# Plain fp32 products for two small score blocks, and a new order of casts, masks and first loads, in a fused attention and expert kernel

## The edit

Blocks 0 and 1 of each pair (RAW = 2) are scored with one product of the plain fp32 inputs, from two tiles of their own (qf, kf) with DMAs of their own, in place of three products of halves; the halves of q now hold seven blocks. At the start, the gates' broadcast is issued ahead of the second pair's loads, one half of it from ScalarE's queue, and the second pair's q from SyncE's queue behind them. A square root of one column is taken early on ScalarE. ScalarE casts fills 2 and 3 ahead of the exponential of block 8. TensorE adds block 1's mask right after its product, and VectorE takes block 1's minimum right after block 0's, ahead of the low parts of fills 2 and 3.

```diff
+    CASTS_FIRST = 5
+    RAW = 2
...
-        qh = sb("qh", [P, 2, NB, P], F32R, actx)
-        ql = sb("ql", [P, 2, NB, P], F32R, actx)
+        qf = sb("qf", [P, 2, RAW, P], F32, actx)
+        kf = sb("kf", [P, 2, RAW * D], F32, actx)
+        qh = sb("qh", [P, 2, NB - RAW, P], F32R, actx)
+        ql = sb("ql", [P, 2, NB - RAW, P], F32R, actx)
...
-                sp.dma_start(qraw[:], q[p]).then_inc(q_in, 16)
+                sp.dma_start(qraw[:], q[p, :, RAW:NB, :]).then_inc(q_in, 16)
+            def load_first(p):
+                if p >= 2:
+                    sp.wait_ge(scored, NB * (p - 2) + RAW)
+                sp.dma_start(kf[:, p % 2, :], k[p, :, 0:RAW * D]).then_inc(first_in[p % 2], 16)
+                sp.dma_start(qf[:, p % 2], q[p, :, 0:RAW, :]).then_inc(first_in[p % 2], 16)
...
-                for h in range(2):
+                for h in range(2 if p else 1):
                     sp.dma_start(c8[h * D:(h + 1) * D, p % 2, :],
...
             sp.dma_start(fr, f_h).then_inc(f_in, 16)
+            load_first(0)
             load_k(0)
             load_q(0)
...
             sp.dma_start(cum_d, fc).then_inc(cum_out, 16)
-            load_k(1)
             sp.wait_ge(cum_out, 16)
             load_c(0)
+            load_k(1)
             load_v(0)
+            sp.dma_start(xst[:].rearrange("p a c -> p (a c)")[:, 0:(NB - RAW) * P],
+                         q[1, :, RAW:NB, :].rearrange("p i r -> p (i r)")).then_inc(q1_in, 16)
+            load_first(1)
             load_c(1)
...
                 if i == 5 and p < PAIRS - 2:
+                    load_first(p + 2)
...
-            split_qk(1)
+            split_k(1)
             split_v(0)
+            split_q(1)
...
             nc.scalar.activation(fl, fr, ACT.Ln).then_inc(log_ok, 1)
+            nc.scalar.activation(rsum[0:HEADS, 0, 0:1], fr[:, 0:1], ACT.Sqrt)
             act.wait_ge(k_in, 16)
             nc.scalar.copy(kh[:, 0, :], kraw[:]).then_inc(k_h, 1)
-            act.dma_start(xst[:].rearrange("p a c -> p (a c)"), q[1].rearrange("p i r -> p (i r)")).then_inc(q1_in, 16)
             act.wait_ge(q_in, 16)
             nc.scalar.copy(qh[:, 0], qraw[:]).then_inc(q_h, 1)
+            act.wait_ge(cum_out, 16)
+            act.dma_start(c8[D:P, 0, :], cum_d[1:2, :].to_broadcast([D, S])).then_inc(c_in[0], 16)
...
             for n in range(-AHEAD, STEPS + 1):
-                if 0 <= n + 2 < STEPS:
+                p, i = tile_of(n - 1)
+                if i != CASTS_FIRST and 0 <= n + 2 < STEPS:
                     exp(n + 2)
-                p, i = tile_of(n - 1)
                 if 0 <= n - 1 < STEPS:
                     for k in fills_of(i):
                         high(p, k)
+                if i == CASTS_FIRST and 0 <= n + 2 < STEPS:
+                    exp(n + 2)
...
             for n in range(-AHEAD, STEPS + TAIL):
-                if 0 <= n + 3 < STEPS:
+                m = tile_of(n + 3)[1]
+                if m != 1 and 0 <= n + 3 < STEPS:
                     masked(n + 3)
+                if m == 0 and 0 <= n + 4 < STEPS:
+                    masked(n + 4)
...
-            MASK_LATER = (1, 4)
+            MASK_LATER = (4,)
...
                 if i == 0:
+                    pe.wait_ge(first_in[p % 2], 32 * (p // 2 + 1))
+                if i == RAW:
                     pe.wait_ge(k_l, p + 1)
                     pe.wait_ge(q_l, p + 1)
...
-                if i < NB - 1:
+                if i < RAW:
+                    nc.tensor.matmul(psum[:, bank, 0:w], qf[:, p % 2, i, :], kf[:, p % 2, 0:w], start=True, stop=False)
+                elif i < NB - 1:
```

More of the change, by code:

```diff
@@ L190, in attention_moe_kernel @@
         actx = ExitStack()
-        qh = sb("qh", [P, 2, NB, P], F32R, actx)
-        ql = sb("ql", [P, 2, NB, P], F32R, actx)
+        qf = sb("qf", [P, 2, RAW, P], F32, actx)
+        kf = sb("kf", [P, 2, RAW * D], F32, actx)
+        qh = sb("qh", [P, 2, NB - RAW, P], F32R, actx)
+        ql = sb("ql", [P, 2, NB - RAW, P], F32R, actx)
         kh = sb("kh", [P, 2, S], F32R, actx)
         kl = sb("kl", [P, 2, S], F32R, actx)
-        qraw = sb("qraw", [P, NB, P], F32, actx)
+        qraw = sb("qraw", [P, NB - RAW, P], F32, actx)
         kraw = sb("kraw", [P, S], F32, actx)
@@ L269, in attention_moe_kernel @@
         c_in = [sem(f"c_in{n}") for n in range(2)]
+        first_in = [sem(f"first_in{n}") for n in range(2)]
         w_in_s = sem("w_in_s"); wo_in_s = sem("wo_in_s")
@@ L579, in _, with split_k @@
                                     pattern=[[-1, P]], channel_multiplier=1).then_inc(const_step, 1)
-            def split_qk(p):
+            def split_k(p):
                 par = p % 2
@@ L592, in split_qk, with split_q @@
                                         ALU.subtract).then_inc(k_l, 1)
-                raw = xst[:].rearrange("p a c -> p (a c)").rearrange("p (i r) -> p i r", r=P) if p == 1 else qraw[:]
+            def split_q(p):
+                par = p % 2
+                raw = qraw[:]
+                if p == 1:
+                    raw = xst[:].rearrange("p a c -> p (a c)")[:, 0:(NB - RAW) * P].rearrange("p (i r) -> p i r", r=P)
                 if p == 1:
@@ L642, in _ @@
             x.then_inc(counts_ok, 1)
-            split_qk(2)
+            split_k(2)
+            split_q(2)
             split_v(1)
@@ L667, in _ @@
                 if p >= 3:
-                    split_qk(p)
+                    split_k(p)
+                    split_q(p)
                 split_v(p)
@@ L1391, in score @@
                 passes = ((qh, kh), (qh, kl), (ql, kh))
-                if i < NB - 1:
+                if i < RAW:
+                    nc.tensor.matmul(psum[:, bank, 0:w], qf[:, p % 2, i, :], kf[:, p % 2, 0:w], start=True, stop=False)
+                elif i < NB - 1:
                     for a, (q_, k_) in enumerate(passes):
-                        nc.tensor.matmul(psum[:, bank, 0:w], q_[:, p % 2, i, :], k_[:, p % 2, 0:w],
+                        nc.tensor.matmul(psum[:, bank, 0:w], q_[:, p % 2, i - RAW, :], k_[:, p % 2, 0:w],
                                          start=a == 0, stop=False)
@@ L1398, in score @@
                         for a, (q_, k_) in enumerate(passes):
-                            nc.tensor.matmul(psum[:, bank + j, 0:w // 2], q_[:, p % 2, i, :],
+                            nc.tensor.matmul(psum[:, bank + j, 0:w // 2], q_[:, p % 2, i - RAW, :],
                                              k_[:, p % 2, j * (w // 2):(j + 1) * (w // 2)],
```

## What the kernel has to compute

```python
# attention: 4 batches x 8 heads, S = 576, D = 64  ->  16 pairs of heads
scores = q @ k.T / sqrt(D)
cum = cumsum(log(clip(f, 1e-4, 1)), axis=-1)
scores = where(causal, -1e9, scores + cum[:, None] - cum[None, :])
attn = exp(scores - max); attn /= sum(attn) + 1e-9
x = attn @ v                                  # 2304 tokens x 512
# dense block, 512 -> 2048 -> 512
h = x @ w_in
g = where(h >= 1, h, where(h <= -1, 0, (h + 1)**2 / 4))
y = g @ w_out
# router and experts, 8 of 512 -> 1024 -> 512
e = argmax(normalised(y) @ normalised(emb).T / tau)
out = gate * (relu(y @ w1[e]) @ w2[e])        # fp32 throughout
```

## Baseline

| what | value |
|---|---|
| median of 3 runs | 860.91 us (859.67 to 863.25) |
| the profiled execution | 863.97 us, its span 861.8 us |
| TensorE busy, share of the span | 839.3 us, 97% |
| VectorE, ScalarE, GpSimd busy | 418.9, 398.5, 363.4 us |
| one pair of heads in the loop (67.39 to 79.74 us, the same copy of L1091 twice) | 12.35 us |
| TensorE busy in 76 to 90 us of the span | 13.15 of 14 us |
| TensorE busy in 12 to 24 us, granted clock | 9.70 of 12 us, 0.86 |
| broadcast c<-cum_d at the start (chain of waits) | from 9.31 us, 3.51 us |

### Its profile

The page is one execution under the profiler, slowest core; times in us unless marked ns, Lnnn a source line. Parts: engine busy times, 40 slices in busy tenths (PEclk is TensorE's granted clock), DMA queues, the critical chain, the costliest instruction groups (busy, mean ns, idle before and its releaser), DMA issues.

```text
span 861.8 us, 13820 instructions
## 1 busy us (share of the span) xinstructions
PE 839.3 (97%) x5050; PEld 785.3 (91%) x5051; DVE 418.9 (49%) x1002; ACT 398.5 (46%) x915; POOL 363.4 (42%) x366
## 2 busy tenths in 40 slices
PE   7899999999999999999999999999999999999996
PEld 5788888888999999999999999999998998998985
DVE  5778888887654544444545445455535210211201
ACT  5677787777665534534444544443332111111221
POOL 6666788885665311102201111074411492010285
PEclk9999999999999999999999999999999999999998
DMA  6467788883200211021021022342223354213041
GB/s 203 151 204 236 234 259 265 256 257 98 56 1 1 90 39 56 31 96 36 24 101 56 29 101 65 113 141 65 66 97 99 109 170 136 67 55 123 24 137 42
DMA packets 66334, 94.58 MB, mean 110 GB/s; under 512 B 6662, under 2 KB 42502, under 8 KB 66256
## 3 DMA queue, kind: packets, MB, share of 16 engines
q1 hardware_dynamic: 58016, 78.84, 30.0%
q10 hardware_dynamic: 6480, 10.03, 3.3%
q0 software_dynamic: 1760, 4.72, 1.5%
HBM read 69.82 MB, written 24.27 MB: 109 GB/s over the span
## 4 chain that ended last, share of the span: by engine, by line
PE 80%; DVE 8%; ACT 6%; issue 5%; DMA 1%; POOL 0%; SPq 0%; DVEq 0%; POOLq 0%; ACTq 0%
PE psum L1467 24%; PE psum L1468 24%; PE psum L1469 24%; DVE pr L1063 3%; ACT pth L828 3%; ACT pr L818 2%; DVE ptl L1085 2%; PE psum L1421 2%; PE psum L1394 2%; PE psum L1438 1%; DVE rden L1069 1%; PE psum L1550 1%; DVE xl L1106 1%; PE psum L1534 0%; PE psum L1535 0%
## 5 line engine op out<-in xcount | busy, mean ns | idle before, releaser
L1467 PE MATMUL psum<-xh,winh 128*128 128x384 f32 x384 | 129.1, 336 | 0.0
L1467 PE MATMUL psum<-gh,wouth 128*128 128x384 f32 x384 | 128.3, 334 | 0.2 <-issue 0.2
L1469 PE MATMUL psum<-xh,winl 128*128 128x384 f32 x384 | 128.4, 334 | 0.0
L1468 PE MATMUL psum<-xl,winh 128*128 128x384 f32 x384 | 128.4, 334 | 0.0
L1469 PE MATMUL psum<-gh,woutl 128*128 128x384 f32 x384 | 128.3, 334 | 0.0
L1468 PE MATMUL psum<-gl,wouth 128*128 128x384 f32 x384 | 128.3, 334 | 0.0
L852 ACT ACTIVATE hpos<-psum,minus 128x384 f32<-128x384 f32 x96 | 55.9, 583 | 141.4 <-DVE hclip L1111 141.1
L1116 DVE TENSOR_TENSOR g<-hpos,hsq 128x384 f32<-128x384 f32 x96 | 65.6, 683 | 109.2 <-ACT hsq L854 109.2
L818 ACT ACTIVATE pr<-pr,mmin 128x64 f32<-128x64 f32 (+2 forms) x144 | 81.5, 566 | 47.8 <-DVE mmin L1063 47.7
L649 POOL TENSOR_TENSOR xst<-xst 128x384 f32<-128x384 f32 x24 | 24.6, 1025 | 176.5 <-DMA xst<-rinv_d 176.3
L1217 DVE SCALAR_TENSOR_TENSOR hl<-psum,hh 128x384 fp32r<-128x384 f32 x48 | 26.7, 557 | 139.5 <-ACT hh L905 139.5
(11 more groups left out here) (230 smaller groups left out, 1900.6 us busy)
## 6 DMA issues: line engine op xcount, KB each, us to landing
praw<-moe_w SPq DMA_DIRECT2D x48, 256.0 KB, 2.7
qraw<-q SPq DMA_DIRECT2D x15, 576.0 KB, 5.5
vraw<-vk SPq DMA_DIRECT2D x16, 320.0 KB, 3.1
xh<-yh_d SPq DMA_DIRECT2D x20, 256.0 KB, 4.1
xl<-yl_d SPq DMA_DIRECT2D x20, 256.0 KB, 4.6
kraw<-k SPq DMA_DIRECT2D x16, 288.0 KB, 4.4
c<-cum_d SPq DMA_DIRECT2D x32, 144.0 KB, 4.1
xa_d<-xo SPq DMA_DIRECT2D x16, 288.0 KB, 3.7
```

The costliest lines, as they stand in the source:

```text
L1467: nc.tensor.matmul(psum_at, ah, bh, start=start, stop=False)
L1468: nc.tensor.matmul(psum_at, ah, bl, start=False, stop=False)
L1469: return nc.tensor.matmul(psum_at, al, bh, start=False, stop=stop)
```

## Expected

TensorE was taken as nearly the limit in the first 200 us; 3.2 + 1.6 + 1.5 = 6.3 us takes 860.9 to about 854.6 us, between 849 and 859.5; faster by over 0.5% 0.65, within 0.5% 0.29, slower 0.06.

## Timing with the edit

The kernel now needs 0.65% less time.

The changed kernel takes 856.84 us (median of 9 runs, 856.2 to 858.31) against 863.14 us (9 runs, 859.67 to 864.41) for the kernel before on the same chip: a ratio of 0.9935, 95% interval 0.9918 to 0.9953, or 5.6 us of 863; the two medians lie 6.3 us apart. Measured again beside the kernel before, the ratio was 0.9942 (0.9921 to 0.9963). The two traces lie 7.3 us apart, more than the ratio says, because the profiled execution of before (863.97 us) was one of its longer ones; that of after took 856.74 us.

What follows compares the result with a forecast made beforehand.

Steps and rivals of the forecast that it cites:

- 3.2 us from the fp32 products: Blocks 0 and 1 in the loop: one plain fp32 product each saves 0.2 us per pair, 3.2 us over 16 pairs.
- 1.6 us from the orders of casts and minimum in the loop: In the loop, casts of fills 2 and 3 first and block 1's early minimum: 0.1 us per pair, 1.6 us in all.
- 1.5 us at the start: TensorE's 1.50 us wait for the first minimum shrinks by about 1 us; half clock behind it may give 0.5 us more.
- The saving of TensorE reaches the end undiminished: First 200 us: TensorE is nearly the limit, so a microsecond saved per pair reaches the end in full.
- The price of a fp32 product: Blocks 0 and 1: two passes of 0.11 to 0.13 us, about 0.24 us per block against 0.34 us for three products.
- Casts of fills 2 and 3 first win 0.1 to 0.2 us in the loop: ScalarE in the loop: casts started after block 8's 0.78 us exponential, their transposes ready only about 0.2 us sooner.
- The 0.5 us for half clock behind that wait: Start, behind the first minimum's wait: the half clock (384-column passes of 0.53 us) may shorten, 0.5 us more.
- GpSimd's smaller split is off the path: GpSimd has 2 of 9 blocks less to split, taken to be off the path; no gain counted.
- The other side: ScalarE idles for the transposes, runs block 8's exponential late; next casts 0.5 us later per pair, about 866 us; slower: 0.06.

## Looking back

### Why the prediction held in the sum and missed in its parts

The forecast was 854.6 us, in a range of 849 to 859.5, as 3.2 us from the fp32 products, 1.6 us from the orders of casts and minimum in the loop, and 1.5 us at the start, together 6.3 us. Measured were 856.84 us and a ratio of 0.9935, 5.6 us. The sum is near, and its parts are the wrong ones: the traces, 7.3 us apart, put 5.1 us into the first 43 us and 2.3 us into the loop, where 1.5 and 4.8 us were forecast; of the 5.6 us between the kernels' runs the loop's 2.3 us leave some 3.3 us to the start. That a loop forecast at twice its size and a start at less than half add up to the measured time is luck.

**Main cause.** Most of the gain is a start with fewer stalls of TensorE and less half clock. Before, in its one trace, TensorE idled 1.50 us for the first minimum and, in the second pair, 1.17 us behind casts that stood in the queue behind block 8's exponential and 1.89 us behind VectorE's sum of the denominators, and ran at half clock behind the first and the last of them (0.76 in 13 to 20 us, 0.72 in 26 to 32 us). After, it idled 1.10 us for the first minimum and 0.20 and 0.19 us in the second pair, with one stretch at half clock (0.77 in 13 to 20 us), and VectorE's copy into rturn in the second pair started at 37.6 us instead of 42.7. A second trace of the changed kernel has 0.57 us for the minimum, then 0.91, 0.89 and 0.34 us, again one stretch (0.72 in 20 to 26 us), and the copy at 38.6 us. The clock of all runs points the same way: the mean granted clock over a whole execution is 0.995 in the median of the runs before and 0.997 after. No single part does it. The fp32 products alone in the kernel before gave 0.09%, the two orders alone 0.25%, products and orders 0.46%, products and new first loads 0.42%, everything 0.65%; everything but the products was no faster than before (1.002).

**"The saving of TensorE reaches the end undiminished": wrong.** The forecast took 0.2 us per pair for the two blocks scored with one fp32 product and, over 16 pairs, the full 3.2 us. The saving on TensorE was right: block 0 and the way to the transposes behind it shrank from 0.32 to 0.22 us, and block 1 by as much. But the pair shrank by 0.10 us with the products alone (12.40 to 12.30 us) and grew by 0.15 us when they were taken out of the changed kernel (12.21 to 12.36 us). Behind block 0 the pair hangs on transposes of fills 2 and 3, their cast on ScalarE and their low part on VectorE, and block 1's product runs beside that path: with the products alone the next transposes came 2.34 us behind the start of block 0 instead of 2.45, still with a wait of 0.20 us for the low part, and from there on nothing was won. A TensorE busy for 123.9 of 130 us (60 to 190 us before) was read as the limit; what ended its waits was the low part.

**The price of a fp32 product: right, a little high.** Two passes at 64 columns start the mask 0.19 us after the block (79.58 to 79.77 us); 0.24 us had been taken, from two recorded passes 0.2 us apart at 240 columns. The Trainium skill (FP8 and Floating Point Precision, "TensorE Precision Notes") speaks of four passes, high and low parts by each other; the trace records two instructions per product and does not show whether each holds two of them.

**Casts of fills 2 and 3 first win 0.1 to 0.2 us in the loop: wrong.** The forecast took fill 2 to be ready 0.2 us before its cast. But the cast starts 0.67 us behind the start of the transposes in both kernels (73.03 to 73.70 and 79.80 to 80.47 us), so it had not waited for the exponential before. With the casts put back the pair was 12.17 us, shorter than 12.21. Block 1's early mask and minimum are what the loop wins by the orders: with the casts behind, they bring the pair from 12.24 to 12.17 us, and both orders together from 12.24 to 12.21 us in most pairs. Without the fp32 products both orders give the loop nothing (12.36 us, and 12.35 in most pairs before). What casts first win is in the second pair, where the trace of before had the cast at 21.56 us, right behind the exponential, and TensorE idle for 1.17 us; with the casts behind again in the changed kernel a wait of 1.09 us was back there, though the time stayed at 856.84 us. The forecast read one steady pair and not the second.

**Start, 1.5 us: the broadcast well sized, the rest not seen.** TensorE's idle 1.50 us for the first minimum was to shrink by 1 us. The minimum came at 11.69 instead of 12.85 us, 1.2 us sooner, but TensorE was done with the first blocks 0.75 us sooner too (10.88 and 11.63 us), so its wait shrank to 1.10 us only, and to 0.57 us in the second trace. The 0.5 us for half clock behind that wait did not come in the first trace (0.77 in 13 to 20 us, 0.76 before) and in the second the half clock came later (1.00 in 13 to 20 us, 0.72 in 20 to 26 us). Putting the first loads back cost the changed kernel 2.8 us at the second pair's copy (40.4 us; 1.8 us against the second trace) and 1 to 1.6 us of the time by the ratios, as TensorE then waited 2.43 us for the minimum and had half clock behind it.

**"GpSimd's smaller split is off the path": wrong.** GpSimd decides the start twice. VectorE's sum of the denominators, nine numbers per row, took 2.49 us and ended with GpSimd's low half of q (25.79 and 25.77 us), 1.73 us with the shorter split of the products alone (27.08 and 27.05 us), and 0.20 us where no such instruction ran. This matches the Trainium skill (SBUF — State Buffer, "Who interferes with whom"), by which VectorE and GpSimd share a pair of ports under an exclusive lock and tensor_scalar can need it; the two ends agree with that rule. Moving the sum one step later in the kernel before took the 1.89 us wait away, and the copy came 1.8 us sooner. But in each of the next four pairs the sum then met another split of GpSimd's and took 0.90 to 0.92 us, and these pairs took 12.83 to 12.86 us; most of the others stayed at 12.35 us, and the kernel was 0.3% slower. And with halves for all blocks under the new loads TensorE stood 3.95 us until the low half of the second pair's q was ready.

**The other side came small.** The forecast named as its strongest rival that ScalarE would run block 8's exponential late and bring the next casts 0.5 us later. ScalarE does stand idle for the transposes (1.50 us) and runs that exponential later, but the casts of fills 4 and 5 follow their transposes by 0.71 us, where it was 0.82. With the casts of fills 2 and 3 put back it is 0.66 us, so the rival's delay is 0.05 us, and the pair is 0.04 us longer by it.

Left open: how the gain divides at the start between the first minimum, the casts, the sum and the clock, since single traces of one kernel differ there by 1 us (37.6 and 38.6 us for the changed kernel) and the kernel before has one trace, among its longer executions.

### What to carry to other kernels

Before time saved on a busy engine is multiplied by the loop's turns, look at what ends that engine's waits: only what lies in front of that chain counts, here 0.10 of 0.20 us per pair. Read the first turns of a loop apart from a steady one, for start-up work of another engine can stall them in ways that no steady turn shows, and idle time there may be paid again at half clock. Parts of a change that each look useless or harmful alone can carry each other: the new loads made GpSimd's split late, and the products that need no split took most of the harm out of it, while the products alone, with the loads in the old order, lengthened TensorE's first wait from 1.50 to 2.54 us.

### What the runs showed of the hardware

A VectorE instruction on nine numbers per row (128x9, tensor_scalar) took 2.49, 1.73, 0.90, 0.60 or 0.18 us, and in the first four cases it ended 0.02 to 0.03 us behind an instruction of GpSimd's that was running when it started. TensorE's half clock came behind idle stretches at the start, and where it fell differed between executions of one kernel: in 13 to 20 us (0.77) in one trace of the changed kernel and in 20 to 26 us (0.72) in the other. The kernel before, with two long waits in its second pair, spread over 859.5 to 865.4 us, the changed one over 856.2 to 858.3 us. The runs' mean granted clocks go with it: four executions of before at 0.998 or 0.999 took 859.5 to 860.2 us, ten at 0.992 or 0.993 took 863.6 to 865.4 us. That the half clock makes the spread was not tested.
